# Local probabilities of nine attention pairs turned by VectorE and moved through DRAM

## The diff under test

For pairs 7 to 15 the local probabilities are no longer transposed by TensorE (PT). VectorE turns their 32 by 32 blocks in place (Pt), four DMAs write them to DRAM (PW), and one DMA reads them back in the order of the transpose (PX). The products PV0 and PV1 of these pairs stand in a part of their own (LATE) behind that of PVd. The tile probT has another order of its axes in all pairs, and PdT0 takes over PT0's distance of three places from the scores.

```diff
-TURN = """PT PdT | PVd PV0 PV1 pool_V+ | S0+ S1+ Sd+ mx0+ mxd+ mx1+ exd+ ex+ | norm+ norm_d+ | Q++ | K++"""
+TURN = """PT PdT | PVd PV0 PV1 pool_V+ | LATE | S0+ S1+ Sd+ mx0+ mxd+ mx1+ exd+ ex+ | norm+ Pt+ PW+ norm_d+ | PX+ Q++ | K++"""
+TURNED = range(7, 16)
...
+                if (own in TURNED and name in ("PT", "PV0", "PV1")) or (own not in TURNED and name in ("Pt", "PW", "PX", "LATE")):
+                    continue
...
-            n = max(n, before + {"PVd": 1, "norm": 1, "PT0": 3}.get(part[0][0], 0))
+            n = max(n, before + {"PVd": 1, "norm": 1, "PT0": 3, "PdT0": 3}.get(part[0][0], 0))
...
-            if part[0][0] in ("PT0", "S0", "pool_V"):
+            if part[0][0] in ("PT0", "PdT0", "S0", "pool_V"):
...
-        probT = sb("probT", [P, 2, NA * KW], where=tokens)
+        probT = sb("probT", [P, NA, 2, KW], where=tokens)
...
+            elif name == "PW":
+
+                n = arg - TURNED.start
+                sp.wait_ge(p_turned, n + 1)
+                for g in range(4):
+                    sp.dma_start(p_dram[n, :, :, g, :].rearrange("x k t -> k x t"),
+                                 prob[g * TB:(g + 1) * TB, arg % 2, :, :].rearrange("k n (e t) -> k (n e) t", t=TB))\
+                        .then_inc(p_out, 16)
+            elif name == "PX":
+
+                n = arg - TURNED.start
+                sp.wait_ge(p_out, 64 * (n + 1))
+                wait_unit(sp, ("PV1", arg - 1))
+                sp.dma_start(probT[:, :, :, :].rearrange("p a h n -> p a (h n)"),
+                             p_dram[n].rearrange("(a x) k g t -> (x k) a (g t)", a=NA)).then_inc(p_in, 16)
...
+                if arg - 2 in TURNED:
+                    dve.wait_ge(p_out, 64 * (arg - 1 - TURNED.start))
...
+            elif name == "Pt":
+                dve.wait_ge(norm_done, arg + 1)
+                here = prob[:, arg % 2, :, :].rearrange("p n k -> p (n k)")
+                nc.vector.transpose(here, here).then_inc(p_turned, 1)
...
+                if arg in TURNED:
+                    pe.wait_ge(p_in, 16 * (arg - TURNED.start + 1))
```

More of the change, by code:

```diff
@@ L36 @@
          "WT", "GP", "GS", "TR", "LG", "LS", "ELT", "SL")
-PARTS = {"Q": ("Qt", "pool_Q"), "K": ("Kt", "pool_K"), "PT": ("PT0", "PT1"), "PdT": ("PdT0", "PdT1")}
+PARTS = {"Q": ("Qt", "pool_Q"), "K": ("Kt", "pool_K"), "PT": ("PT0", "PT1"), "PdT": ("PdT0", "PdT1"), "LATE": ("PV0", "PV1")}
 SECOND = {"S0": "S1", "PT0": "PT1", "PdT0": "PdT1", "PV0": "PV1"}
@@ L231, in load_steps @@
             out.append(("v4", p + 1))
-        elif name in ("HW", "HX"):
+        elif name in ("HW", "HX", "PW", "PX"):
             out.append(s)
@@ L518, in build @@
         low_used = sem("low_used")
+        p_turned = sem("p_turned")
+        p_out, p_in = sem("p_out"), sem("p_in")
         h_turned = sem("h_turned")
@@ L578, in ring @@
             return tok % RING
+        p_dram = nc.dram_tensor("p_dram", (len(TURNED), 4 * NA, TB, 4, TB), F32, kind="Internal").ap()
         h_dram = nc.dram_tensor("h_dram", (len(MOVED), FC, P, CW), F32, kind="Internal").ap()
@@ L772, in act_step @@
                 wait_unit(act, s)
-                copy(probT[:, 0, :], ub[:, 0:NA * KW]).then_inc(free, 1)
+                copy(probT[:, :, 0, :], ub[:, 0:NA * KW].rearrange("p (a n) -> p a n", n=KW)).then_inc(free, 1)
             elif name in ("PdT0", "PdT1"):
@@ L913, in dve_step @@
                 wait_unit(dve, s)
-                nc.vector.tensor_copy(probT[:, 1, :], ub[:, 0:NA * KW]).then_inc(free, 1)
+                nc.vector.tensor_copy(probT[:, :, 1, :], ub[:, 0:NA * KW].rearrange("p (a n) -> p a n", n=KW)).then_inc(free, 1)
             elif name in ("PV0", "PV1"):
@@ L1008, in needs @@
         def needs(name, arg):
+            if name == "PV0" and arg in TURNED:
+                return []
             return [(x, arg) for x in {
@@ L1085, in pe_step @@
                             done = mm(both[w][rows, at_:at_ + size], vloc[HEADS[w], arg % 2, a, h, :],
-                                      probT[HEADS[w], w ^ h, a * KW + skip:a * KW + skip + size], start=True, stop=True)
+                                      probT[HEADS[w], a, w ^ h, skip:skip + size], start=True, stop=True)
                         last.append(done)
```

## The computation

```python
def _attn_ref(q, k, v):                      # q, k, v: (4, 8, 576, 64)
    factor = 4
    q_d = q.reshape(B, H, Sd, factor, D).mean(axis=3)   # k_d, v_d alike
    out_d = sm_attn(q_d, k_d, v_d)
    out_up = np.repeat(out_d, factor, axis=2)
    mask = np.abs(pos[:, None] - pos[None, :]) < factor
    scores = scale * np.matmul(q, k.transpose(0, 1, 3, 2))
    scores = np.where(mask, scores, -1000000000.0)
    scores = scores - np.max(scores, axis=-1, keepdims=True)
    attn = np.exp(scores)
    attn = attn / (np.sum(attn, axis=-1, keepdims=True) + 1e-09)
    out_local = np.matmul(attn, v)
    return (out_up + out_local).astype(np.float32)

def _moe_ref(x, w_gate, w_val, w_out):       # x: (2304, 512), d_ff 1536
    gate = 1.0 / (1.0 + np.exp(-(x @ w_gate)))
    val = x @ w_val
    return (gate * val @ w_out).astype(np.float32)
```

## The kernel as it stood

| | us |
|---|---|
| median of 3 runs | 530.94 |
| lowest to highest | 530.16 to 532.4 |
| the profiled execution's own time | 528.98 |
| its span | 527.2 |

### Profiler output for the unedited kernel

One profiled execution on the slowest core, in us unless ns is written; L12 is line 12 of the kernel. 1 busy time (PEld: TensorE's weight loads), 2 busy tenths in 40 slices (PEclk: granted clock), 3 DMA queues, 4 the chain that ended last, 5 costly groups with the idle time before them and its releaser, 6 DMA issues.

```text
span 527.2 us, 11142 instructions
## 1 busy us (share of the span) xinstructions
PE 487.2 (92%) x4458; PEld 358.7 (68%) x4458; DVE 263.7 (50%) x562; ACT 153.9 (29%) x404; POOL 96.2 (18%) x163
## 2 busy tenths in 40 slices
PE   4568899999999999999999999999999999999982
PEld 2446687787777787777767776776877788764431
DVE  1777997852747486436575747643323201230122
ACT  2336673242333232223132332222123221321022
POOL 3563504410342122210312402100000000000000
PEclk9987799999999999999999999999999999999997
DMA  9999986053425364525454541113276378799939
GB/s 162 181 181 211 275 201 117 22 103 63 75 46 88 91 133 121 143 76 132 119 102 117 124 138 65 60 63 100 80 260 248 129 287 315 273 398 400 396 145 346
DMA packets 146196, 86.80 MB, mean 165 GB/s; under 512 B 101600, under 2 KB 121568, under 8 KB 146144
## 3 DMA queue, kind: packets, MB, share of 16 engines
q1 hardware_dynamic: 146144, 86.08, 59.1%
HBM read 73.47 MB, written 12.58 MB: 163 GB/s over the span
## 4 chain that ended last, share of the span: by engine, by line
PE 72%; DVE 11%; SPq 5%; DMA 4%; ACT 3%; issue 3%; POOL 1%; ACTq 0%; DVEq 0%
PE valb L1134 24%; PE gateb L1134 23%; SPq L609 3%; PE unitb L1237 3%; PE gateb L1256 3%; PE unitb L1161 3%; PE unitb L1186 2%; PE unitb L1144 2%; PE unitb L1066 2%; PE unitb L1085 2%; PE unitb L1040 2%; DMA w_raw<-in_moe_w_val_dram 1%; DMA v<-in_v_dram 1%; DVE mx L871 1%; DVE outs L1305 1%
## 5 line engine op out<-in xcount | busy, mean ns | idle before, releaser
L1134 PE MATMUL valb<-w_hl,xhl 128*128 128x512 f32 x648 | 161.2, 398 | 0.6 <-DVE w_hl L934 0.6
L1134 PE MATMUL gateb<-w_hl,xhl 128*128 128x512 f32 x648 | 160.5, 396 | 0.3 <-ACT xhl L754 0.3
L1134 PEld LDWEIGHTS valb<-w_hl,xhl 128*128 128x128 f32 x648 | 119.3, 188 | 30.0 <-issue 4.5
L1134 PEld LDWEIGHTS gateb<-w_hl,xhl 128*128 128x128 f32 x648 | 119.0, 188 | 29.1 <-issue 4.3
L946 DVE SCALAR_TENSOR_TENSOR hid<-hid,valb 128x512 f32<-128x512 f32 x54 | 36.7, 680 | 89.8 <-PE valb L1134 89.8
L815 ACT ACTIVATE hid<-gateb 128x512 f32<-128x512 f32 x54 | 32.1, 594 | 114.6 <-PE gateb L1134 106.8
L735 POOL TENSOR_TENSOR qd<-qT 128x144 f32<-128x144 f32 x16 | 7.5, 470 | 136.1 <-DVE qT L884 136.1
L938 DVE TENSOR_TENSOR xhl<-xraw,xhl 128x512 fp32r<-128x512 f32 x18 | 12.6, 701 | 28.2 <-ACT xhl L754 28.1
L768 ACT ACTIVATE probd<-unitb,negd 128x144 f32<-128x144 f32 x36 | 13.2, 376 | 41.4 <-DVE negd L891 41.4
L953 DVE STREAM_TRANSPOSE h_blk<-hid 128x512 f32<-128x512 f32 x30 | 21.4, 712 | 1.0
L743 POOL TENSOR_TENSOR vd<-v 72x256 f32<-72x256 f32 x16 | 11.7, 733 | 52.1 <-PE unitb L1066 44.7
(11 more groups left out here) (167 smaller groups left out, 611.8 us busy)
## 6 DMA issues: line engine op xcount, KB each, us to landing
ew_low<-in_moe_w_dram SPq DMA_DIRECT2D x19, 1024.0 KB, 12.0
ew_high<-in_moe_w_dram SPq DMA_DIRECT2D x13, 1024.0 KB, 7.3
h_dram<-h_blk SPq DMA_DIRECT2D x30, 256.0 KB, 2.1
hT<-h_dram SPq DMA_DIRECT2D x120, 64.0 KB, 2.0
vloc<-in_v_dram SPq DMA_DIRECT2D x64, 80.0 KB, 2.8
k_blk<-in_k_dram SPq DMA_DIRECT2D x64, 72.0 KB, 3.1
q_blk<-in_q_dram SPq DMA_DIRECT2D x64, 72.0 KB, 3.1
v<-in_v_dram SPq DMA_DIRECT2D x16, 288.0 KB
```

Of the source, the lines that this page charges most:

```text
L1134: last = mm(bank[:, :], xhl[:, x_slot(i), x, kk, :], w_hl[:, c, m, w, kk, :], start=j == 0, stop=j == len(order) - 1)
```

## Expected

TensorE was taken to bound the kernel where the change acts. Transposes removed (-3.2 us), new breaks (+2.3) and VectorE's transpose (+2.0) made about +1 us, given as 531.7 us, range 527 to 538.

## On the chip

New time over old: 1.0102, so slower.

The changed kernel takes 534.93 us (median of 20 runs) against 528.47 us before (20 runs): ratio 1.0102, 95% interval 1.0075 to 1.0129. The ratio is that of the undisturbed (fast) runs and makes it slower by about 5.4 us; the medians of all runs differ by 6.5 us. The profiled execution took 533.31 us with a span of 531.5 us.

The account below looks back on a forecast made before the run.

Parts of the forecast that it names:

- TensorE bounds the stage: Where the change acts, TensorE is busy nine tenths at full clock; only what shortens or stalls its stream moves the end.
- the DMA queue has idle time: Where the change acts, the DMA queue, like VectorE and ScalarE, was said to have idle time.
- Ten transposes off TensorE: On TensorE's path, ten transposes removed for each of nine pairs: 0.36 us a pair, 3.2 us saved in all.
- One new break per pair in the long matmul stream: v's products leave the pooled product's place and cut one more: 0.25 us each, 2.3 us added for nine.
- VectorE's transpose: Between the two normalisations, an estimated 0.89 us; TensorE loses about a microsecond at two or three pairs, 2 us.
- Work that leaves ScalarE and VectorE: Off the path, 320-column evacuations leave ScalarE and VectorE, which was said to give nothing.
- The way through DRAM: Four writes, 3.1 us to landing, then a read; with their issue an estimated 7 to 9 us behind the transpose.
- this about fits, with some tenths lost: With the products one place later, the DRAM trip about fits; some tenths lost at one or two pairs.
- The likeliest outcome: Whole kernel within 0.5%: chance 0.42, against 0.25 for faster and 0.33 for slower by over 0.5%.

## Review

### Why the prediction was right and wrong

The main cause of the measured loss: the nine pairs' round trips through DRAM stand, with their waits, in the one in-order queue that also brings the hidden values, and TensorE gets both late. In the changed kernel it stood still for 7.3 us at the products with v and 1.4 us at the logits, and ran at half clock behind the two long waits, 4.4 us more (against the same stretches in a kernel whose TensorE was kept busy with added matmuls during these waits). With the transfers taken out and all else left in, the kernel took 522.2 us instead of 534.9, 1.4% less than before the change. With transfers of the same size at the same places of the queue, but from other sources, so that the queue waited for nothing, it took 521.8 us; with all of the queue's waits and a twentieth of the bytes (and TensorE not waiting for the read) 523.4 us; with the waits and all bytes (TensorE again not waiting) 532.0 us. So it takes the waits and the full size together. The books close. The stage is the time from the first to the last logits product of the hidden values that come through DRAM, 227.1 us before. Of its 233.3 us the changed kernel spent 7.6 us in these waits (2.78, 3.47 and 1.36; the fourth, 1.0, lies ahead of it) and 4.4 us on the clock, which leaves 221.3 us, and 221.3 us is what the stage took without the transfers.

Step by step, the forecast of 531.7 us (527 to 538), about 1 us above the kernel before, against a measured loss of 5.4 us:

- That TensorE bounds the stage held: its waits, and its clock behind them, made the result. That the DMA queue has idle time held for the sum (it waited 50.4 us for hidden blocks before the change), and not at the moments that counted.
- Ten transposes off TensorE, 0.36 us a pair, 3.2 us in all, held as far as it can be read: with the transfers taken out, the stage was 5.8 us shorter than before, and the transposes of the stage's eight pairs are 2.9 of that by the forecast's price.
- One new break per pair in the long matmul stream, 2.3 us: wrong, as the breaks were not added. The step took the title of the part for its place, a place being a gap between two runs of 12 long matmuls. The order the kernel lays out puts the products of pairs 7, 8, 9, 12 and 14 in the same place as the pooled product, and from the stage's first logits to its last the units stand in 40 places where they stood in 42. It should have been worked out from the rule for the places. With the late products alone the kernel took 527.7 us against 528.8, but there were 42 places again, so what a break costs stays open.
- VectorE's transpose (0.84 us measured, 0.89 estimated) delaying the pooled transposes by 2 us: wrong. TensorE did not wait for them once in this stretch; before, it had waited 0.5 us.
- Work that leaves ScalarE and VectorE "gives nothing": open. TensorE's wait for ScalarE's exponential fell from 3.6 us to 1.8 in the kernel without the transfers, and to 2.8 with the late products alone, so part of it comes from the order; no run parts the two. With the 0.5 us and the 2.9 us of transposes, these 1.8 us make 5.2 of the 5.8 us; the rest is put down to the two places fewer, which is argued and not measured.
- The way through DRAM: 7 to 9 us behind the transpose was right for pair 9 (8.1 us), and too little for pair 13 (11.6 us), since the queue was held when the block was ready. The step that failed is the next one, that with the products one place later "this about fits, with some tenths lost": this term was some tenths and measured 12.0 us in the stage. It counted a place that pair 9 does not have, took the queue for free, looked at no other reader of the queue, and left out the clock.

That the time fell in the range is luck. Without the way through DRAM the terms came to +1.1 us, and the stage was 5.8 us shorter; this error of 6.9 us offset more than half of the 12.0 us that the transfers cost and that the sum had at some tenths. The starting point was off too: 531.7 us is 0.8 us above the 530.94 us of three runs, where the sum of 1.1 gives 532.0, and the kernel before took 528.47 us in 20 runs. The likeliest outcome was given as within 0.5%, and 1.0% slower came.

Two sentences of the Trainium skill bear on this. "DMA: Bandwidth & Descriptors", section "Two DMAs through the same engine are not ordered", has the issuing engine wait on the first DMA's semaphore before it issues the dependent one; this kernel does so, and the trace agrees: the read of pair 13 left at 296.93 us, when the writes issued from 292.89 had landed, and whatever stood behind it in the queue waited with it. "TensorE: Matmul & The Clock Gate", section "What's actually happening", has a gate that activity opens, with the two levels of 1.2 and 2.4 GHz; the trace agrees in its levels (0.50 and 1.00) and in that matmuls put into the wait kept the upper one.

### What to carry to other kernels

Before moving data by DMA to relieve a busy engine, follow the in-order queue that will carry it in time: the waits that come to stand in it, who else reads from it, and how long before its reader each read would leave. The sum of its slack is no answer: it hardly differed between kernels that lost 7.1 us and nothing. Taking away one late reader's wait shows the next one; only taking the transfers away showed what they cost. If units are placed by a rule, work out where they land before pricing a move, and give a wait of some microseconds on TensorE the price of the wait plus that of the clock behind it.

### What the runs showed of the hardware

A wait of less than 2 us can cost the clock. In the kernel that kept the traffic while TensorE did not wait for the probabilities, TensorE idled 1.92 us before 219.94 and again before 267.70 us; the granted clock behind was 0.52 (221.15 to 223.00 us), and the 12 long matmuls took 4.45 and 4.47 us instead of 2.85. In the changed kernel the wait of 1.36 us before 264.29 us left the clock at 1.00 (window 264 to 268 us). What decides between the two no run shows.

The bytes were harmless: 29,520 packets more (175,664 against 146,144), with nobody waiting for them and their data from DRAM, left the stage at 221.3 us, the same as without them.
